# Attention, a dense layer and routed experts on one core: closing the program's block without the drain of GpSimd's descriptor queues

## The chip, the cores and the metric

The kernel runs on 1 core of one Trainium2 chip. The metric is the device time of one execution in microseconds (us), lower is better. What is compared is the median of several executions of the same kernel.

## The reference

The input is eight sequences of 512 rows, each with 32 state rows. Rows and state attend to each other per head, the two results are joined to 8 x 544 = 4352 token rows of 512, then come a dense layer and a layer of eight experts, of which each token uses the one with the largest gate. All of it is in float32.

```python
def _attn_ref(x, state):                      # B, H, S, Ns, D = 8, 8, 512, 32, 64
    a = softmax(scale * x @ state.T)          # rows read the state
    xread = a @ state
    a2 = softmax(scale * state @ x.T)         # the state reads the rows
    sread = a2 @ x
    return concatenate([xread, sread], axis=2)

def _moe_ref(x, w_in, w_out):                 # 512 -> 2048 -> 512
    h = x @ w_in
    return (h - tanh(h)) @ w_out

def _moe2_ref(x, w_gate, w1, w2):             # 8 experts, 512 -> 1024 -> 512
    logits = x @ w_gate
    e = argmax(logits, axis=1)
    gate = softmax(logits)[range(N), e]
    return gate * (maximum(x @ w1[e], 0) @ w2[e])
```

(Shortened: softmax stands for the reference's own exponentials, maxima and sums.)

## The kernel before, in words

The whole program stands in one block (line 349). Inside the block every engine has a program of its own, written out by hand: `sync` (SP, the loads and stores of direct DMAs), `gpsimd` (POOL), `scalar` (ACT), `vector` (DVE) and `tensor` (PE). The engines meet through semaphores alone, and the order on each engine is the order in which its function lists the work.

The first stage goes over nine groups of columns (eight sequences, and one group for the state rows), 16 chunks of the hidden layer each. It makes attention and the dense layer, and writes each token's row to a table in device memory (`x2_rows`), together with a table of tokens sorted by expert (`expert_tokens`).

The second stage goes over tiles of 128 tokens of one expert each. It is written as one function per engine for tile j, in two loops: the first MINT = 34 tiles always run, the tiles up to CAPT = 41 only as far as `last`, the number of the last tile. For one tile POOL gathers 128 rows of `x2_rows` (line 517), PE turns them and multiplies twice, ACT scales the result by the gate (line 720), and POOL scatters the 128 rows to `out_rows` (line 531, in `scatter`). Before that scatter ACT loads the rows' places (`put`, line 736).

Gathers, scatters and the entries of the token table are the indirect DMAs. GpSimd itself writes their descriptors, into descriptor queues that the profile lists as q0, software_dynamic. All other DMAs are issued by SP and ACT, on other queues.

The end of POOL's program, after the last tile, is:

```python
            scatter(last)                                                            # L603
            pool.wait_ge(gathered, (last + (1 + AHEAD - FIRST)) * 16)                # L604
            pool.wait_ge(scattered, (last + 1) * 16)                                 # L605
```

Each indirect DMA adds 16 to its semaphore once its bytes have landed, so with these two waits POOL leaves its program when the last gather and the last scatter have landed. SP's program ends with the same kind of wait on the stores of the rows and on the entries of the token table (`zero_row_stored`, `x2_stored`, `table_written`). The early gathers are waited for by PE, which reads them.

Where the block is closed, the engines' programs end in a branch to a common closing part. The profile gives that branch, and all instructions of the closing part, line 84 (the line that opens the list of contexts). As built from the kernel before, the closing part is: on ACT, PE, DVE and SP a drain (an instruction that waits until the engine's own work is done) which also counts up a semaphore, and then a wait for the release; on POOL a drain without a semaphore, then a semaphore instruction that waits until the four others have counted, and one that releases them. This drain of POOL is the one that also settles GpSimd's descriptor queues. The program's start (all its instructions have line 1501) has a barrier of the same build, with a drain on each of the five engines.

Of the kernel before, what the change touches and what calls it, by code (L numbers as in the profile page):

```python
# [23 lines left out]
def attention_moe_kernel(nc, x_rows, x_cols, state_cols, w_in, w_out, w_gate, w_experts, out):  # L24
# [59 lines left out]
    with ExitStack() as ctx:  # L84
# [261 lines left out]

            return PY[i] if t < B else PY[i + 2]

        block = ctx.enter_context(nc.Block())

        @block.sync
        def _(sp):
# [1159 lines left out]
```

## Time and profile before

| | |
|---|---|
| median of 3 runs | 1194.22 us (1194.12, 1194.22, 1197.6) |
| the profiled execution, its own time | 1194.62 us |
| its span, first to last instruction of the program | 1192.9 us |
| granted TensorE clock, mean over the span | 0.99 |
| PE busy (matmuls) | 1153.9 us, 97% of the span |
| DVE, ACT, POOL busy | 706.9, 648.6, 517.6 us |

The span runs from the program's first instruction to its last, the semaphore instructions of the closing part among them. The execution's own time is 1.72 us longer than the span. Busy time counts instructions that an engine itself runs. Branches, register and semaphore instructions and drains are run by the engine's sequencer and are left out of busy time; a query by line shows them, with a "q" behind the engine's name (POOLq is GpSimd's sequencer).

### The profile page before, as it was taken

To read this page: it belongs to the slowest core of one execution; us is meant where nothing else is said; L and a number is where in the kernel's file an instruction comes from. 1 tells how busy PE (TensorE), PEld (TensorE's weight loads), DVE (VectorE), ACT (ScalarE), POOL (GpSimd) and SP (SyncE) were. 2 spreads that over 40 slices of the span, in tenths; PEclk is the share of its full clock that TensorE was granted. 3 is DMA by queue.
4 is the path that set the end of the run, shared out by engine and by line. 5 is a ranking of instruction groups with operands and counts; after the bars stand their busy time and mean duration, and the time that the engine had idled before them with its cause. 6 is when DMAs were issued, how large, how long until landed. Compare 5 with 4: busy or idle time off the path is not lost.

```text
span 1192.9 us, 19892 instructions
## 1 busy us (share of the span) xinstructions
PE 1153.9 (97%) x6508; PEld 917.2 (77%) x6509; DVE 706.9 (59%) x952; ACT 648.6 (54%) x1138; POOL 517.6 (43%) x381
## 2 busy tenths in 40 slices
PE   5899999999999999999999999999999999999995
PEld 4577777777777777777778877888888888888884
DVE  3888888888887888888885776000606050482300
ACT  2777676676776767757665643333333333333331
POOL 3353243334443334433424345444545454655543
PEclk8999999999999999999999999999999999999998
DMA  9120300303003030030110425111524242463111
GB/s 334 53 77 1 109 1 10 101 1 109 1 1 109 1 84 26 1 107 1 37 54 2 142 98 187 42 44 44 158 70 143 70 142 79 138 209 99 48 44 34
DMA packets 54399, 89.71 MB, mean 75 GB/s; under 512 B 16832, under 2 KB 34882, under 8 KB 53316
## 3 DMA queue, kind: packets, MB, share of 16 engines
q1 hardware_dynamic: 35140, 68.76, 18.1%
q0 software_dynamic: 7568, 20.03, 5.1%
q10 hardware_dynamic: 11632, 0.15, 0.5%
q8 instruction: 35, 0.57, 0.3%
q14 instruction: 24, 0.20, 0.1%
HBM read 70.21 MB, written 20.02 MB: 76 GB/s over the span
## 4 chain that ended last, share of the span: by engine, by line
PE 87%; DVE 3%; DMA 2%; POOL 2%; ACT 2%; issue 2%; SPq 1%; ACTq 0%; DVEq 0%; POOLq 0%
PE ps L1175 82%; PE ps L1427 3%; DVE u L1027 1%; PE ps L1245 1%; POOL xx L505 1%; DMA wg<-in_w_gate 1%; POOL g_lo L580 1%; DVE u L1029 1%; DVE u L1024 1%; PE ps L1195 1%; DMA Araw<-x_rows,take 1%; ACT u L669 1%; ACT u L666 0%; SPq L376 0%; ACT big L670 0%
## 5 line engine op out<-in xcount | busy, mean ns | idle before, releaser
L1175 PE MATMUL ps<-W,A 128*128 (+1 forms) x1872 | 448.3, 395 | 1.9 <-ACT A L714 1.3
L1175 PEld LDWEIGHTS ps<-W,A 128*128 128x128 f32 x1872 | 345.5, 188 | 73.1 <-issue 2.6
L580 POOL TENSOR_TENSOR g_lo<-u,g_hi 128x512 fp32r<-128x512 f32 (+1 forms) x144 | 178.6, 1240 | 395.8 <-ACT g_hi L676 233.2
L1175 PE MATMUL ps<-g_hi,wout 128*128 128x512 f32 x1024 | 337.6, 391 | 0.0
L1175 PE MATMUL ps<-A,G 128*128 128x512 f32 x768 | 207.5, 406 | 16.7 <-DMA wg<-in_w_gate 8.7
L1175 PEld LDWEIGHTS ps<-g_hi,wout 128*128 128x128 f32 x1024 | 192.2, 188 | 40.7
L1027 DVE COPY_PREDICATED u<-big,th 128x512 f32<-128x512 uint8 (+1 forms) x144 | 203.0, 1410 | 21.5 <-DVE u L1024 13.6
L1175 PEld LDWEIGHTS ps<-A,G 128*128 128x128 f32 x768 | 140.4, 191 | 79.6 <-issue 34.6
L1175 PE MATMUL ps<-g_lo,wout 128*128 128x512 f32 x512 | 199.2, 389 | 0.0
L1013 DVE CAST W<-xn 128x1024 fp32r<-128x1024 f32 x28 | 20.4, 728 | 268.6 <-PE ps L1175 268.4
L666 ACT ACTIVATE u<-ps 128x512 f32<-128x512 f32 (+1 forms) x144 | 82.8, 575 | 140.5 <-PE ps L1175 80.2
L1024 DVE SCALAR_TENSOR_TENSOR u<-u,ps 128x512 f32<-128x512 f32 (+1 forms) x144 | 93.5, 650 | 93.9 <-ACT big L670 93.6
L708 ACT ACTIVATE th<-ps 128x1024 f32<-128x1024 f32 x39 | 40.0, 1026 | 139.8 <-PE ps L1175 139.8
L720 ACT ACTIVATE sread<-ps,put 128x512 f32<-128x512 f32 x39 | 26.8, 687 | 161.0 <-PE ps L1175 150.0
L1175 PEld LDWEIGHTS ps<-g_lo,wout 128*128 128x128 f32 x512 | 96.2, 188 | 20.5
L537 POOL TENSOR_TENSOR A<-xx,A 128x512 fp32r<-128x512 f32 x40 | 54.7, 1369 | 116.1 <-ACT xx L704 112.9
L542 POOL TENSOR_TENSOR A<-u,A 128x1024 fp32r<-128x1024 f32 x39 | 98.7, 2529 | 5.3 <-ACT u L715 5.2
L1029 DVE TENSOR_TENSOR u<-ps,u 128x512 f32<-128x512 f32 (+1 forms) x144 | 95.3, 662 | 5.0
L676 ACT CAST g_hi<-u 128x512 fp32r<-128x512 f32 (+1 forms) x144 | 87.5, 608 | 3.5 <-DVE u L1029 3.4
L669 ACT ACTIVATE u<-u 128x512 f32<-128x512 f32 (+1 forms) x144 | 88.0, 611 | 0.0
L531 POOL DMA_INDIRECT out_rows<-sread,put x39 | 46.4, 1189 | 94.0 <-ACT sread L720 90.1
L670 ACT ACTIVATE big<-ps 128x512 uint8<-128x512 f32 (+1 forms) x144 | 83.0, 576 | 0.0
(180 smaller groups left out, 1161.7 us busy)
## 6 DMA issues: line engine op xcount, KB each, us to landing
xn<-in_w_experts SPq DMA_DIRECT2D x32, 512.0 KB, 3.6
xr<-in_x_cols SPq DMA_DIRECT2D x16, 512.0 KB, 4.6
xn<-in_x_rows SPq DMA_DIRECT2D x8, 1024.0 KB, 7.4
x_rows<-xr SPq DMA_DIRECT2D x32, 256.0 KB, 3.8
sp<-in_w_experts SPq DMA_DIRECT2D x16, 512.0 KB, 3.8
xr<-in_w_experts SPq DMA_DIRECT2D x16, 512.0 KB, 3.4
win<-in_w_in SPq DMA_DIRECT2D x4, 1024.0 KB, 12.2
Araw<-in_w_out SPq DMA_DIRECT2D x6, 512.0 KB, 4.8
```

Source lines behind the costliest of these rows:

```text
L531: nc.gpsimd.indirect_dma_start(out, bass.IndirectOffsetOnAxis(ap=put[:, 0:1], axis=0), y_rows, None, bounds_check=TOK - 1, oob_is_err=Fals ...
L537: nc.gpsimd.tensor_tensor(xe_lo.rearrange("p k s -> p (k s)"), xe_raw, xe_hi.rearrange("p k s -> p (k s)"), ALU.subtract).then_inc(xe_lo_m ...
L542: nc.gpsimd.tensor_tensor(he_lo.rearrange("p k s -> p (k s)"), h_raw, he_hi.rearrange("p k s -> p (k s)"), ALU.subtract).then_inc(he_lo_ma ...
L580: nc.gpsimd.tensor_tensor(g_lo[:, c % GR, 0:n], u[:, c % 2, 0:n], g_hi[:, c % GR, 0:n], ALU.subtract).then_inc(g_lo_made, 1)
L666: nc.scalar.activation(u[:, c % 2, 0:n], h, ACT.Tanh, scale=INNER).then_inc(v_made, 1)
L669: nc.scalar.activation(u[:, c % 2, 0:n], u[:, c % 2, 0:n], ACT.Square, scale=OUTER).then_inc(poly_made, 1)
L670: nc.scalar.activation(big[:, c % 2, 0:n], h, ACT.Square, scale=0.5 ** 0.5 / SMALL).then_inc(big_made, 1)
L676: nc.scalar.copy(g_hi[:, c % GR, 0:n], u[:, c % 2, 0:n]).then_inc(g_hi_made, 1)
L1024: nc.vector.scalar_tensor_tensor(uu, uu, 1.0, h, ALU.subtract, ALU.mult).then_inc(near_made, 1)
L1027: nc.vector.copy_predicated(uu, big[:, c % 2, 0:n], tt).then_inc(tanh_chosen, 1)
L1029: nc.vector.tensor_tensor(uu, h, uu, ALU.add).then_inc(g_made, 1)
L1175: return nc.tensor.matmul(o, l, r, start=start, stop=stop)
```

## The change

```diff
-        block = ctx.enter_context(nc.Block())
+        block = ctx.enter_context(nc.Block(no_gpsimd_drain=True))
```

The option changes the closing part and nothing else: on every engine the program's own instructions are the same, in the same order. As built after the change, POOL has no drain in the closing part; its two semaphore instructions stay. ACT, PE, DVE and SP have a plain drain that counts nothing, then a separate semaphore instruction that counts up, then the wait for the release as before. So one drain of POOL is gone, and each of the four others has one semaphore instruction more. The barrier at the program's start keeps its five drains.

## Rows read from the trace of the kernel before

**Rows 1.** The page's first two parts: busy time by engine, and PE's 40 slices.
```profile
span 1192.9 us, 19892 instructions
PE 1153.9 (97%) x6508; PEld 917.2 (77%) x6509; DVE 706.9 (59%) x952; ACT 648.6 (54%) x1138; POOL 517.6 (43%) x381
PE   5899999999999999999999999999999999999995
```

**Rows 2.** Timeline from 1178 us on: start us, us, engine line operation [idle before].
```profile
1177.62 2.91 PE L1175 MATMUL ps<-W,A 128*128 x11
1179.49 0.35 ACTq L736 DMA_DIRECT2D put<-expert_tokens  x1
1181.21 0.69 ACT L720 ACTIVATE sread<-ps,put 128x512 f32<-128x512 f32 x1 [5.96 <-DMA put<-expert_tokens]
1182.80 1.00 POOL L531 DMA_INDIRECT out_rows<-sread,put  x1 [4.43 <-ACT sread L720]
```

**Rows 3.** Line 84, the closing part: duration ns min/median/max, first and last start us.
```profile
L84 POOLq EVENT_SEMAPHORE  x2: 17/17/17, 1192.7 to 1192.8; - x2
...
L84 SPq DRAIN  x1: 13/13/13, 1102.4 to 1102.4; - x1
L84 DVEq DRAIN  x1: 2061/2061/2061, 1119.8 to 1119.8; - x1
L84 PEldq DRAIN  x1: 2137/2137/2137, 1178.4 to 1178.4; - x1
L84 ACTq DRAIN  x1: 717/717/717, 1181.2 to 1181.2; - x1
L84 POOLq COMPARE_BRANCH  x1: 38/38/38, 1185.5 to 1185.5; - x1
L84 POOLq DRAIN  x1: 7017/7017/7017, 1185.6 to 1185.6; - x1
L84 SPq EVENT_SEMAPHORE  x1: 17/17/17, 1192.8 to 1192.8; - x1
```

**Rows 4.** Windows before, during and after the last scatter's landing: busy us by engine (instructions), clock, DMA.
```profile
core 0: us, PE busy (x) PEld busy (x) DVE busy (x) ACT busy (x) POOL busy (x), PEclk, DMA share, GB/s
1172.00:1182.80 10.80, 7.27 (x34) 5.31 (x32) 0.00 (x0) 3.30 (x4) 3.44 (x3) 1.00 0.17 50
1182.80:1185.50 2.70, 0.00 (x0) 0.00 (x0) 0.00 (x0) 0.00 (x0) 1.00 (x1) 1.00 0.19 73
1185.50:1192.90 7.40, 0.00 (x0) 0.00 (x0) 0.00 (x0) 0.00 (x0) 0.00 (x0) 0.51 0.00 0
```

**Rows 5.** DMA issues from 1181 us on: median us to landing.
```profile
out_rows<-sread,put POOLq DMA_INDIRECT x1, 2.7
```

**Rows 6.** The chain that ended last, its pieces on GpSimd's sequencer at the end.
```profile
1182.57 0.04 POOLq L604
1182.61 0.04 issue
1182.65 0.03 POOLq L605
1182.68 0.11 issue
```

**Rows 7.** Line 1501, the program's start with its barrier.
```profile
L1501 POOLq EVENT_SEMAPHORE  x2: 17/17/17, 0.6 to 0.7; - x2
...
L1501 DVEq DRAIN  x1: 10/10/10, 0.2 to 0.2; - x1
...
L1501 SPq DRAIN  x1: 7/7/7, 0.2 to 0.2; - x1
L1501 ACTq DRAIN  x1: 8/8/8, 0.3 to 0.3; - x1
...
L1501 POOLq DRAIN  x1: 183/183/183, 0.4 to 0.4; - x1
L1501 PEldq DRAIN  x1: 8/8/8, 0.4 to 0.4; - x1
L1501 POOL MEMSET const-uint8-127<- x1: 116/116/116, 0.4 to 0.4; 128x1 uint8 x1
```

**Rows 8.** Line 531, all scatters: duration ns min/median/max, and the time to landing.
```profile
L531 POOL DMA_INDIRECT out_rows<-sread,put x39: 1004/1007/1942, 719.7 to 1182.8; - x39
...
DMA to landing us min/median/max: 2.3/2.8/6.5
```

## The prediction
> **What bounds the kernel now.** I read the page first: PE is busy for 97% of the span, and the 40 slices of PE show nines from the third to the last but one [rows 1]. So the body of the program is bound by matmuls, and a change that leaves every engine's program alone cannot shorten it. The diff touches only what follows the last tile, so the question is how long the program takes to close, and what it waits for there.
>
> For that I went to the timeline of the last microseconds [rows 2]. The last matmul ends at 1177.62 + 2.91 = 1180.53 us. ACT scales the last tile from 1181.21 us on, and POOL issues the last scatter at 1182.80 us for 1.00 us. Nothing follows in this view, although the span goes on to 1192.9 us. That is a stretch of 9 us in which no engine has anything to do, and the reader should ask what fills it.
>
> The timeline leaves sequencer instructions out, so the next view is the query by line on the closing part [rows 3]. POOL's branch out of its program, which carries the wait for the scatter, runs at 1185.5 us. That fits the scatter itself: it is issued at 1182.80 us [rows 2] and lands 2.7 us later [rows 5], at 1185.5 us. Then POOL's sequencer runs a DRAIN of 7017 ns, from 1185.6 to about 1192.65 us. Its two semaphore instructions follow at 1192.7 and 1192.8 us, the second of which releases the other engines, whose last instructions end the span.
>
> The last view asks whether that drain waits for anything that the program still needs [rows 4]. In the 7.40 us from 1185.50 us on, no engine runs an instruction and the DMA engines move 0 GB/s. The other four engines had drained long before: the latest is ACT, at 1181.2 + 0.72 = 1181.9 us [rows 3]. So POOL's drain alone sets the end of the program, after all work is done.
>
> **The change, part by part.** *Removed: POOL's drain.* It takes 7.017 us [rows 3], and nothing lies beside it [rows 4], so all of it is on the path that sets the end. With it goes one step of the sequencer, between the drain and the semaphore instruction behind it. Such steps take 0.04 to 0.11 us between POOL's sequencer instructions nearby [rows 6]. I take 0.04, since both instructions around the step stand alone without a wait. Together 7.06 us, with ends of 7.02 and 7.13.
>
> *Late next: the scatter's landing.* The drain did not hide a wait. POOL's own wait for `scattered` ends at 1185.5 us before the drain begins, and it stays. After the change the two semaphore instructions run at about 1185.6 us, and the others' last at about 1185.8 us. The program then ends with its last scatter, and none of the 2.7 us to landing is saved.
>
> *Added: one semaphore instruction each on ACT, PE, DVE and SP.* Each takes 17 ns by the rows of the same kind [rows 3]. The latest engine, ACT, leaves its drain at 1181.9 us, 3.6 us before POOL comes to the barrier. They cost nothing; if POOL came first, they would cost one instruction and one step, under 0.15 us.
>
> *Moved: the count.* On those four engines the count is taken off the drain and put behind it. No DMA and no queue is passed, and the same 3.6 us cover it.
>
> *A rule on drains.* The drains at the program's start take 7 to 10 ns on four engines and 183 ns on POOL, whose last MEMSET ends at about the same time [rows 7]; at the close, three of the others take 0.7 to 2.1 us [rows 3], so the length of a drain differs by its place. The Trainium skill, "VectorE: DVE Perf Modes", section "The DRAIN you can't avoid", tells of drains that belong to the runtime's opening and closing on all five engines, with a constant 12 ns or so. By that figure the change would be worth 0.01 us and the time would stay at 1194.2 us. The row with 7017 ns is this program's own, so the measured number decides.
>
> *Sum.* The profiled execution took 1194.62 us, its span being 1192.9 us. 1194.62 - 7.06 = 1187.56 us, and the span becomes 1185.8 us. The profiled execution was 0.40 us above the median of the runs, 1194.22 us, so I forecast 1187.16 us, in round numbers **1187.2 us**. That is 0.59% less. About 0.3%, or 3.6 us, is what a measurement of this kernel can tell from no change.
>
> **Rivals.** *The work comes back after the program (A).* What the drain settles in the descriptor queues may have to be done anyway by what closes an execution. If that is done within the measured time, the drain's 7.02 us come back, and the time is 1187.16 + 7.02 = 1194.2 us. For it: the drain is long although nothing is in flight [rows 4], so it is work of its own, and whoever uses the queues next may need it. Against it: the execution's own time is only 1.72 us longer than the span, and these microseconds may also hold what comes ahead of the first instruction. If something outside the span finds the queues unsettled, it need not lie inside the metric. The Trainium skill, "Runtime: NRT & Kernel Launch", section "The ~15µs preamble/postamble breakdown", lists what the runtime does after a kernel: a barrier of some 1.5 us, a reset of semaphores of some 1.5 us, and a barrier with the re-arming of the DMA rings of some 2 us. Some 5 us, an estimate from that page, would not fit into 1.72 us, so by that list the closing lies outside the metric; no row here shows it.
>
> *Part of it comes back (B).* A plain drain on another engine in the closing part costs up to 2.061 and 2.137 us [rows 3]. If the metric's own end makes POOL's sequencer spend that much, the time is 1187.16 + 2.1 = 1189.3 us.
>
> *It comes back at the start, and longer (C).* This is the case that ends slower. The program's first barrier still has a drain on POOL, now 183 ns [rows 7]. It may be short because the execution before left clean queues. If the closing drain is left out, the drain at the start of the next execution would find what is left. Its place is ahead of the first load, where no engine has work, so all of it counts. Its price is at least 7.017 - 0.183 = 6.83 us, which gives 1187.16 + 6.83 = 1194.0 us. GpSimd's own work also varies: the longest scatter issue takes 1942 ns against a usual 1007 [rows 8]. A drain longer by that 0.94 us gives 1194.9 us, slower than before. It decides at a first drain of 7.24 us (0.18 + 7.06); to be told from no change it would need 0.18 + 7.06 + 3.6 = 10.8 us. Against it: before that drain the queues have been idle since the execution before, and what closes an execution may settle them outside the metric.
>
> *The drain is not in the compared time (D).* If the end of an execution were taken before POOL's last instruction, nothing would change: 1194.2 us. Against it: the own time exceeds the span, which contains the drain. I count it with A.
>
> **How the numbers follow.** The forecast has a chance of 0.76, since the drain is alone on the path and 7.02 us are measured. B has 0.05, A with D 0.14, C 0.05, of which 0.02 within 0.3% and 0.03 slower by more. Faster by over 0.3% means under 1190.6 us: the forecast and B, 0.81. Same: 0.14 + 0.02 = 0.16. Slower: 0.03.
>
> The forecast's own bounds are the runs of before less the gain: the lowest, 1194.12 - 7.13 = 1187.0 us, the highest, 1197.6 - 7.06 = 1190.5 us. Below I allow 0.6 us more, about one and a half times the 0.40 us between the profiled execution and the median: 1186.4 us. From 1186.4 to 1190.6 us the range holds nearly all of the forecast and B, about 8 in 10. A and C lie outside.
>
> **What would show it.** Right: line 84 has no DRAIN on POOL; its semaphore instructions start at about 0.1 us after its branch; the span ends some 0.3 us behind the scatter's landing, near 1185.8 us; POOL's drain on line 1501 is still some 0.2 us; the own time stays some 1.7 us above the span. A would show as a span shorter by 7 us with an own time that is not shorter; C as a long DRAIN on line 1501 with all first loads moved back. The forecast is wrong if the median is over 1190.6 us, or if the closing got shorter and the gain went to another place in the span.

## The result, and the profile after

The changed kernel takes **1188.68 us** (median of 5 runs, 1188.05 to 1189.83) against 1195.62 us before (median of 5 runs; the three of the table above and two more). The ratio is 0.9944 with a 95% interval from 0.9929 to 0.9959, so 0.56% less; between the two medians it is 6.94 us. Forecast were 1187.2 us and a gain of 7.06 us.

The profile of the changed kernel has a span of 1188.0 us and an own time of 1189.83 us. Line 84, the closing part, answers to [rows 3] (duration ns min/median/max, first and last start us):

```profile
L84 SPq EVENT_SEMAPHORE  x2: 17/17/17, 1104.6 to 1187.9; - x2
L84 DVEq EVENT_SEMAPHORE  x2: 21/21/21, 1124.1 to 1187.9; - x2
L84 PEldq EVENT_SEMAPHORE  x2: 51/51/51, 1182.8 to 1187.9; - x2
L84 ACTq EVENT_SEMAPHORE  x2: 17/17/17, 1184.1 to 1187.9; - x2
L84 POOLq EVENT_SEMAPHORE  x2: 17/17/17, 1187.8 to 1187.9; - x2
...
L84 ACTq DRAIN  x1: 717/717/717, 1183.4 to 1183.4; - x1
L84 POOLq COMPARE_BRANCH  x1: 38/38/38, 1187.6 to 1187.6; - x1
```

POOL's drain of 7017 ns is gone. POOL leaves its program at 1187.6 us and its semaphore instructions follow at once. Each other engine now has two semaphore instructions; the first of the latest engine, ACT, runs at 1184.1 us, 3.5 us ahead of POOL. The windows answer to [rows 4]:

```profile
core 0: us, PE busy (x) PEld busy (x) DVE busy (x) ACT busy (x) POOL busy (x), PEclk, DMA share, GB/s
...
1184.90:1187.60 2.70, 0.00 (x0) 0.00 (x0) 0.00 (x0) 0.00 (x0) 1.00 (x1) 0.50 0.19 73
1187.60:1188.00 0.40, 0.00 (x0) 0.00 (x0) 0.00 (x0) 0.00 (x0) 0.00 (x0) 0.50 0.00 0
```

The empty stretch behind the last landing has shrunk from 7.40 to 0.40 us. The timeline answers to [rows 2]:

```profile
1179.78 2.91 PE L1175 MATMUL ps<-W,A 128*128 x11
...
1183.38 0.69 ACT L720 ACTIVATE sread<-ps,put 128x512 f32<-128x512 f32 x1 [5.96 <-DMA put<-expert_tokens]
1184.96 1.00 POOL L531 DMA_INDIRECT out_rows<-sread,put  x1 [4.43 <-ACT sread L720]
```

The last matmul ends at 1179.78 + 2.91 = 1182.69 us, 2.16 us later than before. From there to the end of the span it is 1188.0 - 1182.69 = 5.3 us; before it was 1192.9 - 1180.53 = 12.4 us. So the closing part gave 7.1 us, and this one execution's body happened to be 2.16 us longer, which shows in the span: 1192.9 - 1188.0 = 4.9 us. The five executions of the changed kernel have spans from 1186.2 to 1188.0 us; the profiled one is the longest.

Nothing came back elsewhere. The own time is 1.83 us longer than the span (1.72 us before; 1.7 to 1.9 us in the five executions of the changed kernel), and the start is as in [rows 7]:

```profile
L1501 POOLq DRAIN  x1: 182/182/182, 0.4 to 0.4; - x1
```

### The profile page after: what moved, and what is told of

It is laid out like the page before. It is cut to its first block, busy times and chain, and to the rows that moved or that the text cites. A ratio compares the mean times of both kernels' runs of the same rounds, so it can differ in the third digit from the quotient of the medians.

```text
span 1188.0 us, 19895 instructions
## 1 busy us (share of the span) xinstructions
PE 1154.8 (97%) x6508; PEld 917.3 (77%) x6509; DVE 707.4 (60%) x952; ACT 649.4 (55%) x1138; POOL 518.1 (44%) x381
## 4 chain that ended last, share of the span: by engine, by line
PE 86%; DVE 6%; POOL 2%; DMA 2%; ACT 2%; issue 2%; SPq 0%; ACTq 0%; DVEq 0%; POOLq 0%
PE ps L1175 81%; PE ps L1427 3%; DVE u L1027 2%; POOL xx L505 1%; PE ps L1245 1%; DVE W L1015 1%; DMA wg<-in_w_gate 1%; POOL g_lo L580 1%; DVE u L1024 1%; DVE W L1013 1%; DVE u L1029 1%; PE ps L1195 1%; ACT u L669 1%; ACT u L666 0%; DMA xr<-in_x_cols 0%
## 6 DMA issues: line engine op xcount, KB each, us to landing
win<-in_w_in SPq DMA_DIRECT2D x4, 1024.0 KB, 12.4
```

## The experiments

The first four kernels ask whether the drain alone makes the gain, and what its 7 us are.

**1. The drain put back by hand.** The changed kernel, with one drain behind POOL's last wait. The added count carries that wait, and nobody reads it:

```diff
             pool.wait_ge(scattered, (last + 1) * 16)
+            pool.sem_inc(scatters_begun, 1)
+            pool.drain()
```

> The changed kernel with one drain put back by hand as POOL's last instruction, behind its waits; the closing part stays as changed (plain drains and separate counts on the other four engines, no drain of POOL's own). Theory D (the drain is the whole gain, a piece of POOL's own work): the drain takes 7.0 us again, the time is that of before, ratio 1.000 within 0.002, some 1195 us. Rival R (the rebuilt closing part makes the gain, or POOL's drain is only long where it stands in the closing part): the drain is short, under 1 us, and the time stays near 1188.7 us, ratio 0.994.

Measured: ratio to before 1.0001 (0.9993 to 1.001), median 1193.72 us beside 1194.21 us. The query on the drain's line:

```profile
L607 POOLq DRAIN  x1: 7015/7015/7015, 1181.9 to 1181.9; - x1
```

With the rebuilt closing part and the drain, all the gain is gone. The drain is the whole of it; the separate counts on the other engines are worth nothing that can be measured.

**2. The drain beside the landing.** The changed kernel, with the drain ahead of the two waits:

```diff
             scatter(last)
+            pool.drain()
             pool.wait_ge(gathered, (last + (1 + AHEAD - FIRST)) * 16)
             pool.wait_ge(scattered, (last + 1) * 16)
```

> The changed kernel with a drain on POOL between the issue of the last scatter and the waits for its landing, 2.7 us before the landing. Theory D (a fixed piece of work that waits for nothing): it runs from the end of the issue for 7.0 us beside the landing and ends 7.0 - 1.7 = 5.3 us after it; the time is 1188.7 + 5.3 = 1194.0 us, ratio to before 0.9985. Rival L (the drain first waits until the descriptor queues are empty and then works): it takes 1.7 + 7.0 = 8.7 us and the time is that of before, 1195.6 us. Rival W (the drain only waits, for something timed from the issue of the last DMA): it ends at the same time after the issue as before, so it takes 8.7 us too, and the next run tells W from L.

Measured: ratio 0.9994 (0.9985 to 1.0003), median 1193.48 us. The median doesn't tell 0.9985 from 1.000, so the trace has to (the drain's line, then the last scatter in the timeline):

```profile
L604 POOLq DRAIN  x1: 8256/8256/8256, 1181.2 to 1181.2; - x1
```
```profile
1181.43 1.00 POOL L531 DMA_INDIRECT out_rows<-sread,put  x1 [4.59 <-ACT sread L721]
```

The sequencer starts the drain at 1181.2 us, before the engine has the scatter. The scatter's issue ends at 1182.43 us, and the drain at 1181.2 + 8.26 = 1189.5 us: 7.0 us of work behind the issue. Here the landing lies beside that work, so from the end of the issue to the end of the span (1190.0 us) it is 7.6 us, against 1192.9 - 1183.8 = 9.1 us before. The duration alone (8.26 us) tells nothing, since it holds 1.2 us of the issue. The 7.0 us behind the issue do: under L and W the drain would have ended some 1.7 us later. So the drain does not put its work off until the last scatter has landed; run 5 shows that it does not end before that either.

**3. More drains.** The kernel before, its closing drain kept:

```diff
             pool.dma_start(table..., blank).then_inc(table_written, 16)
+            pool.wait_ge(table_written, 16)
+            pool.drain()
+            pool.drain()
...
+            pool.wait_ge(table_written, 16 * (1 + NT))
+            pool.drain()
             pool.wait_ge(tables_ready, 1)
```

> The kernel before (closing drain kept) with three drains of POOL more: one after its first DMA has landed (the blank table), a second right behind it, and one before the loop over tiles, when all entries of the token table and three gathers have gone through the queue. Theory D with a fixed price: the first, the third and the closing one take 7.0 us each, whatever the number of DMAs since the drain before (1, some 37, some 75). The second either takes 7.0 us too or next to nothing; next to nothing would mean that a drain with no DMA since the one before is free. Rival P (the price goes by the number of DMAs since the drain before): the first takes next to nothing, under 0.3 us, the third some 2.3 us, the closing one some 4.7 us. The time gets longer by what lies on the path, up to 7 us for the third one; the first two lie in a stretch where POOL waits.

Measured, one execution: 1192.99 us. The four drains by their lines:

```profile
L490 POOLq DRAIN  x1: 143/143/143, 12.6 to 12.6; - x1
L491 POOLq DRAIN  x1: 34/34/34, 12.8 to 12.8; - x1
L600 POOLq DRAIN  x1: 3082/3082/3082, 711.6 to 711.6; - x1
...
L84 POOLq DRAIN  x1: 6352/6352/6352, 1184.3 to 1184.3; - x1
```

The fixed price falls. With no DMA since the drain before it is 0.034 us, with one 0.143 us, with 37 (34 entries, three gathers) 3.08 us, with 77 (38 gathers, 39 scatters) 6.35 us. That is about 0.05 us and 0.082 us for each DMA, the small entries of 8 bytes a row costing as much as rows of 2 KB. Each indirect DMA here has 128 rows, so the runs don't tell a price by the DMA from one by the row. The one DMA ahead of the first drain is the blank of the token table, a direct DMA that GpSimd issues as well; with it GpSimd has 1 + 34 + 3 + 38 + 39 = 115 DMAs in all. The expected 2.3 and 4.7 us had shared out 7.0 us by counts (with some 75 for the 77), and both came out higher: 115 DMAs at 0.082 us would make 9.5 us at the end of the kernel before, not 7.0.

**4. A pause ahead of the drain.** The kernel before, with three fills of buffers that nobody reads any more:

```diff
             pool.wait_ge(scattered, (last + 1) * 16)
+            pool.sem_inc(scatters_begun, 1)
+            for idle in (xn, xr, sread_buf):
+                nc.gpsimd.memset(idle[:], 0.0)
```

> The kernel before (closing drain kept) with three fills of idle buffers on POOL between the landing of the last scatter and the closing drain, some 5 us in all. Theory D (work of its own): the drain still has 7.0 us to do after the last fill, and the span grows by the 5 us. Rival W (a wait timed from the last DMA or its landing): the fills use up the wait, the drain ends some 7 us after the landing, 2 us after the last fill, and the span stays as it was.

Measured, one execution: 1200.39 us. The drain's line, and the last fill in the timeline:

```profile
L84 POOLq DRAIN  x1: 11422/11422/11422, 1186.6 to 1186.6; - x1
```
```profile
1190.09 0.95 POOL L608 MEMSET sread<- 128x1024 f32 x1
```

The drain ends at 1186.6 + 11.4 = 1198.0 us, 7.0 us behind the last fill (1191.04 us). The pause used up none of it: the 7.0 us are work of the drain, not a wait for something that runs by itself. It is also a reminder in reading: a drain's duration includes what its engine still has to finish ahead of it.

The next three test the price by the DMA, and whether it can be paid under cover.

**5. A drain in each tile.** The kernel before, its closing drain kept:

```diff
                 scatter(j - 1)
                 he_lo_of(j)
+                pool.drain()
```

> The kernel before (closing drain kept) with one more drain on POOL at the end of each tile of the loop. The runs so far give, for drains with nothing in flight, 0.034 us with no DMA since the drain before, 0.143 us with 1, 3.08 us with 37, 6.35 us with 77: about 0.05 + 0.082 us for each DMA. Theory P (the price is for each DMA since the last drain, and the drain waits for no landing): each tile's drain takes about 0.2 us (2 DMAs), the first 3.3 us (40 DMAs), the closing one 0.14 us (1 DMA); POOL has room for it in the loop, so the time is that of the changed kernel, some 1189 us, ratio to before 0.994. Rival L (a drain waits for what is in flight): each takes 2 us or more, the scatters come later, and the time is above that of before. Rival D (a fixed price for any drain with DMAs before it): 7 us in each tile, some 270 us of POOL in all, the time far above.

Measured: ratio 0.9938 (0.9925 to 0.9951), median 1185.65 us beside 1193.93 us on that chip. The lines of both drains:

```profile
L595 POOLq DRAIN  x38: 2658/2662/7472, 717.5 to 1171.5; - x38
```
```profile
L84 POOLq DRAIN  x1: 130/130/130, 1181.0 to 1181.0; - x1
```

The closing drain is still there and takes 0.13 us, and the time is that of the changed kernel (0.9941 in run 8). In the loop most drains show about 2.66 us, of which 2.4 us are the subtraction in front of them (line 542); the other 0.24 us are about the price of two DMAs. The first one, of 7.47 us, ends 3.4 us behind its subtraction, the price of the 40 DMAs ahead of it.

Nine of the others end later behind their subtraction than that, for another reason. The longest of these, the subtraction in front of it, and the scatter before that with its time to landing:

```profile
L595 POOLq DRAIN  x1: 5597/5597/5597, 1098.0 to 1098.0; - x1
```
```profile
1098.76 2.44 POOL L542 TENSOR_TENSOR A<-u,A 128x1024 fp32r<-128x1024 f32 x1
```
```profile
L531 POOL DMA_INDIRECT out_rows<-sread,put x1: 1947/1947/1947, 1096.8 to 1096.8; - x1
...
DMA to landing us min/median/max: 6.7/6.7/6.7
```

The subtraction ends at 1101.20 us, the scatter lands at 1096.8 + 6.7 = 1103.5 us, and the drain ends at 1098.0 + 5.6 = 1103.6 us. All nine, and nine more in run 9, end 0.12 to 0.13 us behind the landing of the scatter ahead of them, and 0.4 to 2.5 us behind the subtraction. So rival L is right in one half: a drain does not end before the DMAs in flight have landed. It is wrong in the other: by run 2 the work on the DMAs before goes on meanwhile, and here nothing gets slower, since PE doesn't wait for the drains. From 712 us on, over the tiles, PE's waits add up to 1.3 us, beside 1.8 us in the kernel before.

**6 and 7. One drain late, one early.** The kernel before, with one more drain behind the first loop over tiles (6), or after seven tiles (7):

```diff
             with pool.Fori(1, MINT) as j:
                 expert_tile(j)
+            pool.drain()                       # 6

-            with pool.Fori(1, MINT) as j:      # 7
+            with pool.Fori(1, 8) as j:
+                expert_tile(j)
+            pool.drain()
+            with pool.Fori(8, MINT) as j:
                 expert_tile(j)
```

> The kernel before with one more drain on POOL behind the first loop over tiles: 104 DMAs before it, 11 behind it. Theory P with a ceiling (115 DMAs took 7.02 us, where 0.05 + 0.082 us each would be 9.5 us, so no more than some 85 are paid for): 7.0 us there, and 0.95 us in the closing drain. Rival, no ceiling (the entries of the token table, or the first DMAs, cost less): 8.6 us there or another number off 7.0; the closing one 0.95 us as well.

> The kernel before with one more drain on POOL after seven tiles: 52 DMAs before it, 63 behind it. Theory P: 0.05 + 0.082 x 52 = 4.3 us there and 5.2 us in the closing drain, and the span shorter at its end by 7.0 - 5.2 = 1.8 us unless the stop in the middle delays PE. Rival (other numbers than the line through the earlier drains, for instance steps): off by more than 0.3 us.

Measured, one execution each: 1191.25 and 1190.28 us. First the late one: its two drains, and the instruction in front of the first.

```profile
L600 POOLq DRAIN  x1: 11786/11786/11786, 1113.1 to 1113.1; - x1
```
```profile
L84 POOLq DRAIN  x1: 957/957/957, 1188.3 to 1188.3; - x1
```
```profile
1113.09 3.24 POOL L542 TENSOR_TENSOR A<-u,A 128x1024 fp32r<-128x1024 f32 x1
```

The drain ends at 1124.9 us and the subtraction at 1116.33 us: 8.6 us for 104 DMAs, and 0.957 us for the last 11. So there is no ceiling at 7.0 us; I had expected one. Then the early one:

```profile
L600 POOLq DRAIN  x1: 6639/6639/6639, 793.1 to 793.1; - x1
```
```profile
L84 POOLq DRAIN  x1: 5298/5298/5298, 1183.0 to 1183.0; - x1
```
```profile
792.99 2.38 POOL L542 TENSOR_TENSOR A<-u,A 128x1024 fp32r<-128x1024 f32 x1 [0.23 <-ACT u L718]
```

The drain ends at 793.08 + 6.64 = 799.72 us (793.08 is its start, less rounded), 4.35 us behind the subtraction, for 52 DMAs; the closing one has 5.30 us for 63. All counts from 0 to 104 lie on one line, 0.05 + 0.082 us each, within 0.1 us. Only the full program, 115 DMAs with no drain under way, lies off it: 7.02 us are the price of 85, so some 30 are not paid for there.

The traces show one place where some of it may be paid. In the changed kernel, too, the last scatter but one, the 114th of GpSimd's DMAs, begins late. Pieces of the chain that ended last, first for that scatter and then for the last one (start us, us, what):

```profile
1175.51 0.03 POOLq L531
1175.54 1.33 issue
1176.87 0.04 POOLq L541
1176.90 0.18 issue
1177.09 3.79 DMA out_rows<-sread,put
...
1184.18 0.03 POOLq L531
1184.21 0.53 issue
1184.73 0.04 POOLq L604
```

The unexplained "issue" is 1.33 us for the 114th and 0.53 us for the 115th. The extra 0.8 us is there in the kernel before, the changed kernel and runs 1, 2 and 4 (no drain until then), and gone in runs 3, 5, 6 and 7 (a drain until then). In run 6 the same pieces are:

```profile
1176.31 0.52 issue
...
1177.05 4.39 DMA out_rows<-sread,put
```

My reading is that the queues are full at the 114th and GpSimd settles part of them before it can go on. No run shows that they are full; the runs show only that a drain anywhere before takes the 0.8 us away. Nor does it follow from the line that some 30 DMAs at 0.082 us, 2.5 us, would be done in 0.8 us. What is done in the 0.8 us, and where the rest is paid, stays open.

**8. The changed kernel again**, beside run 5, no edit.

> The changed kernel once more, on the same chip and beside the same runs of before as the kernel with a drain in each tile. All theories: ratio to before 0.994 within 0.001, some 7 us less.

Measured: ratio 0.9941 (0.9924 to 0.9957), median 1186.63 us beside 1193.93 us.

**9. Both: a drain in each tile, none at the close.** The edit of run 5 in the changed kernel. It asks whether the two savings add up.

> The changed kernel (no closing drain) with a drain on POOL at the end of each tile of the loop. The traces so far show a second price of an unsettled queue: with no drain under way, the 114th of GpSimd's 115 DMAs (the last scatter but one) starts 1.66 us after its release instead of 0.85 us, in before, the changed kernel and the runs with a drain only at the end; with a drain under way it doesn't. Theory Q (the queue is full at that point and GpSimd settles part of it there): here the 114th starts 0.85 us after its release, ACT's last scaling waits 0.12 us for PE instead of 0.69 to 1.17 us, and from PE's last matmul to the end of the span it is 4.7 us, against 5.3 to 5.8 us in the changed kernel; the time is 0.6 us or more under the changed kernel's, which a median can't show: ratio to before 0.9935 within 0.0015. Rival (the longer start belongs to that place in the program, whatever was drained): 1.66 us again and 5.3 us or more to the end.

Measured: ratio 0.9927 (0.991 to 0.9943), median 1186.03 us beside 1194.87 us. The last two scatters in its timeline:

```profile
1172.20 0.69 ACT L721 ACTIVATE sread<-ps,put 128x512 f32<-128x512 f32 x1 [4.02 <-PE ps L1176]
...
1173.78 1.01 POOL L531 DMA_INDIRECT out_rows<-sread,put  x1 [2.67 <-ACT sread L721]
...
1180.04 0.69 ACT L721 ACTIVATE sread<-ps,put 128x512 f32<-128x512 f32 x1 [5.13 <-PE ps L1176]
1181.62 1.00 POOL L531 DMA_INDIRECT out_rows<-sread,put  x1 [4.24 <-ACT sread L721]
```

The 114th starts 1173.78 - 1172.89 = 0.89 us after ACT's scaling; in the changed kernel it was 1.69 us. It is also quicker to land, 2.8 us after its start instead of 3.8 us (4.3 us in run 8); why is not shown. By both together the places of the last tile (`put`), whose load waits for that landing, are there in time, and the last scaling waits for PE ("<-PE ps"), where the changed kernel and the one before wait for that load ("<-DMA put", [rows 2]). The chain of run 9 has PE's last matmuls in it:

```profile
1174.20 5.73 PE ps L1176 x24
```

From there, 1179.93 us, to the end of the span (1184.66 us, less rounded) it is 4.7 us, against 5.3 us in the changed kernel's profile and 5.8 us in that of run 8. This 0.6 to 1.1 us is shown in the traces of one execution each; the intervals of the ratios of runs 8 and 9 overlap, so it is not shown in the time. And the start alone doesn't make it: in run 6 the 114th starts as early, but takes 4.4 us to land, the last scaling waits for the load again, and from PE's last matmul to the end it is 6.3 us, or 5.3 us without that run's closing drain of 0.96 us.

## Why the prediction was right

- *What bounds the end.* Right as read: POOL's drain alone set the end, and nothing lay beside it. The span now ends 0.4 us behind the scatter's landing, where I had said 0.3.
- *The size of the removed term.* 7.06 us forecast; 7.1 us in the trace, from the last matmul to the end (12.4 less 5.3 us), 6.94 us between the medians. That the medians come so close is luck, since the interval of the ratio leaves room for a gain from 4.9 to 8.5 us; the trace is what shows the size. Run 1 shows that it is the drain and nothing else of the edit.
- *Late next.* Right: the landing of 2.7 us stayed whole [rows 5].
- *The added and moved instructions.* Right at nothing: ACT counts 3.5 us ahead of POOL, and run 1 with all of them has a ratio of 1.0001.
- *The absolute time.* 1.5 us too low. The median of before that I subtracted from was of three runs; with two more it is 1195.62 us, 1.40 us higher. The gain was sized right, the base moved by the spread of the runs.
- *The rivals.* A and B (the work comes back after the program) are out for the metric: own time less span is 1.83 us against 1.72 us, and 1185.61 - 1183.9 = 1.7 us in run 8. C (it comes back at the start) is out by 182 ns on line 1501. D is out by the gain itself. B's price was misread, though it made no difference: the 2.1 us of PE's drain [rows 3] are no price of a plain drain. It ends at 1178.4 + 2.14 = 1180.5 us with the last matmul [rows 2], and ACT's of 0.72 us with the last scaling, so both were waiting for work of their own engine. None of the runs shows what becomes of the unsettled queues after the program; the metric doesn't hold it. The constant 12 ns or so of the Trainium skill ("VectorE: DVE Perf Modes", "The DRAIN you can't avoid") is told there of the runtime's own drains; the program's drains on POOL that had DMAs before them took from 0.13 to 8.6 us here.
- *What I did not ask.* I took the 7 us as a given. Whether they were fixed or grew with the program made no difference to this edit, but it decides what the same edit is worth elsewhere; my own first theory, a fixed price, fell with run 3, and the ceiling I put in its place fell with run 6.

## What to carry to other kernels

When a timeline ends well before the span does, query the closing line for sequencer instructions: here the drain there was paid in full, since no engine had anything else to do. If the program already waits for its own gathers and scatters, GpSimd's drain at the close can be left out, as here; no run shows what another program would find behind it. The drain cost some 0.05 us and 0.082 us for each of GpSimd's DMAs (up to 104 of them), so it is worth looking for where there are many. And if it has to stay, drains in slack along the way make the last one cheap: one in each tile left 0.13 us at the close, for the same time. The slack has to hold the landing of the last DMA before each drain, up to 2.4 us behind the engine's own work in run 5.

## What was not expected of the hardware

- GpSimd's drain has a price by the DMA (of 128 rows), the same for 8 bytes a row and for 2 KB: 0.034 us with none since the drain before, 0.143 with one, 3.08 with 37, 5.30 with 63, 6.35 with 77, 8.6 with 104.
- It ends no earlier than 0.12 us behind the last landing (18 drains of runs 5 and 9), but its work on the DMAs before runs beside that landing (run 2).
- After 113 DMAs without a drain, the next one started 0.8 us late, and the closing drain then cost 7.02 us, less than the 8.6 us after 104.
- A drain's record starts when the sequencer reaches it. In runs 2, 4, 5, 6 and 7 it holds 1.2 to 4.4 us of the engine's earlier instructions, which have to be taken off before it is read as a price.
